# Attention, mixture of experts and feed-forward on one core: tokens of nine tiles sorted by their larger expert, first feed-forward group gathered during expert 7

### What does this kernel compute?

```python
def reference(**kwargs):
    ...
    attn_out = _attn_ref(**attn_kwargs)                    # 2 x 8 heads, 768 tokens, 64 wide, masked softmax
    x = np.ascontiguousarray(attn_out.transpose(0, 2, 1, 3)).reshape(B * S, H * D)   # 1536 tokens x 512
    x = _moe_ref(x=x, **moe_kwargs)
    return _moe2_ref(x=x, **moe2_kwargs)

def _moe_ref(x, w_gate, w_noise, noise, w1, w2):           # 8 experts, 512 -> 1024 -> 512
    noisy_logits = x @ w_gate + np.log1p(np.exp(x @ w_noise)) * noise
    top2 = np.argpartition(-noisy_logits, 2, axis=1)[:, :2]
    ...                                                    # top2_w: softmax over the two logits
    for e in range(E):
        for k in range(2):
            mask = top2[:, k] == e
            h = np.maximum(x[mask] @ w1[e], 0.0)
            out[mask] += top2_w[mask, k, None] * (h @ w2[e])

def _moe2_ref(x, w_in, w_out):                             # 512 -> 2048 -> 512
    h = x @ w_in
    g = h * (1.0 / (1.0 + np.exp(-1.702 * h)))
    return (g @ w_out).astype(np.float32)
```

### What does the change do?

1. Nine of the twelve token tiles (`SORTED`, 1152 tokens) are put into another order for the feed-forward stage: sorted by the larger of the token's two experts. The router makes the position `pos_i` of each token with two more small products and some small VectorE instructions (the gates move behind them), and a record of 8 words per token (`rec`: two slots, token number, two gates). GpSimd scatters the records to `rec_dram` with nine indexed DMAs during experts 1 and 2, and SP loads them back in sorted order as `rec_s`. Tiles 9 to 11 keep their order.
2. Group g of the sorted tiles needs only the expert tiles up to the largest expert in it. VectorE works that out (`needs`), GpSimd reads it into registers (`need`, 3 loads), and `gather_y` waits for that many tiles and not for all. With the reference's inputs, 425 of the 1152 tokens have a larger expert of 4 or less, so group 0 (384 tokens) needs 5 tiles; group 1 needs 7 and group 2 needs 8.
3. GpSimd splits chunks 0 and 2 of `w_in`, issues the six gathers of group 0, splits chunks 4 and 6, scales and adds the three token tiles itself (`first_x2`), and splits `w_out` chunk 0. The other eleven chunks (`LATE`) are split during group 0, their high parts made by ScalarE, one for each slice f. TensorE transposes the three tiles right behind the output of expert 7, into three banks.
4. Rows of the sorted groups go out by indexed scatters from GpSimd (three for each of three groups); the last group by three SP DMAs of 256 KB in place of one of 768 KB. `ys_dram` is filled in advance for tiles 6 to 14 (nine tiles, written by experts 1 to 4 of the loop) in place of tiles 8 to 14.
5. The overflow tiles are one loop on TensorE in place of nested unrolled code. No overflow tile runs with these inputs. `PREP` is 5, 9, 13. ScalarE and VectorE have group 0 unrolled ahead of their loops.

```diff
+        def filled_by(t):
+            return ((E - 2, E - 1, E), (E + 1, E + 2), (E + 3, E + 4), range(E + 5, TILES))[t] if t < 4 else ()
...
-        order = [(b, c) for b in range(E + 2) for c in range(8)]
+        order = [(b, c) for b in range(E) for c in range(8)]
+        order += [(E, 0), (E, 2), (E, 4), (E, 6), (E + 1, 0)]
+        LATE = [(E + 1, 1), (E + 1, 2), (E, 1), (E, 3), (E + 1, 3), (E, 5), (E, 7), (E + 1, 4), (E + 1, 5), (E + 1, 6), (E + 1, 7)]
+        order += LATE
...
-            for g in range(GROUPS):
-                sp.wait_ge(s_oa, LEAD + 2 * g + 2)
-                sp.wait_ge(s_od, LEAD + g + 1)
...
-                sp.dma_start(out_rows[g // half, :, g % half * GT:(g % half + 1) * GT, :], out_sb[:]).then_inc(s_out, 16)
+            for j, (s, n) in enumerate(((s_oa, 2 * GROUPS - 1), (s_od, GROUPS), (s_oa, 2 * GROUPS))):
+                sp.wait_ge(s, LEAD + n)
+                sp.dma_start(out_rows[B - 1, :, NT - GT + j, :], out_sb[:, j]).then_inc(s_rows, 16)
...
             for t in range(2, E):
                 gather_x(t)
+                if t == 2:
+                    pool.wait_ge(s_class, 1)
                 for c in range(8):
                     release(t - 2, c)
                     split_chunk(t, c)
+                    if t == 2:
+                        scatter_record(c)
+                    elif t == 3 and c < SORTED - 8:
+                        scatter_record(8 + c)
+            need = [pool.value_load(needs[0:1, g:g + 1], min_val=1, max_val=TILES) for g in range(SG)]
...
+            def gather_y(T, k_):
+                j = T % GT
+                if k_ == 0:
+                    if T == 0:
+                        pool.wait_ge(s_rec, 16)
+                        pool.wait_ge(s_fill, 16 * JB * (TILES - E + 2))
+                        pool.wait_ge(s_xT, DC * E)
+                    if j == 0:
+                        pool.wait_ge(s_ys, (need[T // GT] if T < SORTED else used) * (16 * JB) + LEAD)
...
+            def first_x2(j):
+                pool.wait_ge(s_yg[j][0], 16)
+                pool.wait_ge(s_yg[j][1], 16)
+                nc.gpsimd.tensor_tensor(yg[:, j], yg[:, j], rec_f[:, 8 * j + 3:8 * j + 5, None].to_broadcast([P, 2, DM]), ALU.mult).then_inc(s_x2a, 1)
+                pool.wait_ge(s_x2a, LEAD + j + 1)
+                nc.gpsimd.tensor_tensor(yg[:, j, 1], yg[:, j, 0], yg[:, j, 1], ALU.add).then_inc(s_x2, 1)
...
+            for n, bc in enumerate(LATE):
+                if n < 2 * GT:
+                    gather_y(GT + n // 2, n % 2)
+                split_next(*bc)
...
-            over(E)
+            with pe.If(used > E):
+                with pe.Fori(E, used) as tile:
+                    over_tile(tile)
...
+                    pe.wait_ge(s_split, split_by(E, 6))
+                if f == GC // 2:
+                    pe.wait_ge(s_split, split_by(E, 7))
...
             for j in range(GT):
-                transpose_x2(j, j, 1)
-            pe.wait_ge(s_split, LEAD + 8 * (E + 1))
+                pe.wait_ge(s_x2, LEAD + j + 1)
+                for c in range(DC):
+                    mm = nc.tensor.transpose(first_bank(j)[:, c * P:(c + 1) * P], yg[:, j, 1, c * P:(c + 1) * P], ident[:])
+                mm.then_inc(s_x2T, 1)
...
+                    if first_group and f + 1 < len(LATE):
+                        high_w(*LATE[f + 1])
...
-            for j in range(GT + 1):
-                if j < GT:
-                    act.wait_ge(s_yg[j][0], 16)
-                    scale_x2(j, j, 1)
-                if j:
-                    high_x2(0, j - 1, j - 1)
+            for j in range(GT):
+                high_x2(0, j, j, True)
+            high_w(*LATE[0])
             hidden(0, 0)
```

More of the change, by code:

```diff
@@ L92, in attention_moe_ffn @@
         noise_sb = sb("noise_sb", [P, TT, E])
-        slot_i = sb("slot_i", [P, 2, TT], I32)
         gate = sb("gate", [P, 2, TT])
@@ new lines, in _ @@
+            split_next(E, 0)
+            split_next(E, 2)
+            for T in range(GT):
+                for k_ in range(2):
+                    gather_y(T, k_)
+            split_next(E, 4)
+            split_next(E, 6)
+            for j in range(GT):
+                first_x2(j)
+            split_next(E + 1, 0)
+            for n, bc in enumerate(LATE):
+                if n < 2 * GT:
+                    gather_y(GT + n // 2, n % 2)
+                split_next(*bc)
+            for g in range(GROUPS):
+                for T in range(GT * (g + 2), min(GT * (g + 3), TT)):
+                    for k_ in range(2):
+                        gather_y(T, k_)
+                if g < SG:
+                    scatter_out(g)
@@ L729, in _ @@
             nc.tensor.matmul(psM[:, 0:TT * E], tri[:], flat, start=True, stop=True).then_inc(s_rank, 1)
+            pe.wait_ge(s_mine, 1)
+            flat = mine[:].rearrange("p e t -> p (e t)")
+            nc.tensor.matmul(psT[:, 1, 0:SORTED * E], one[:], flat, start=True, stop=True)
+            nc.tensor.matmul(psT[:, 1, 256:256 + SORTED * E], tri[:], flat, start=True, stop=True).then_inc(s_mrank, 1)
             idle_products(22)
@@ L792, in transpose_y @@
             def transpose_y(t, j):
+                if t == 0 and j == 0:
+                    pe.wait_ge(s_class, 1)
                 pe.wait_ge(s_ya, 2 * (t + 1))
@@ L1132, in rows_y @@
                 dve.wait_ge(s_ys, LEAD + 16 * JB * t)
-                at_least(dve, s_fill, 16 * JB * min(t, TILES - E))
+                at_least(dve, s_fill, 16 * JB * sum(len(filled_by(i)) for i in range(t)))
                 V.tensor_copy(y_sb[:, j], rows_bank(t, j)[0:PB]).then_inc(s_ybd, 1)
@@ L1203, in group @@
                 dve.wait_ge(s_down, LEAD + GC * g + GC)
-                dve.wait_ge(s_out, LEAD + 16 * g)
+                if not first_group:
+                    dve.wait_ge(s_out, 16 * GT * g)
                 V.tensor_copy(out_sb[:, 1], out_bank[1]).then_inc(s_od, 1)
-            for j in range(GT + 1):
-                if j < GT:
-                    dve.wait_ge(s_yg[j][1], 16)
-                    add_x2(j, j, 1)
-                if j:
-                    low_x2(0, j - 1, j - 1)
+            for j in range(GT):
+                low_x2(0, j, j, True)
             hidden(0, 0)
-            with dve.Fori(0, GROUPS - 1) as g:
+            group(0, False, True)
+            with dve.Fori(1, GROUPS - 1) as g:
                 group(g, False)
@@ L1255, in _ @@
             attention_over(act)
-            for s in (s_ys, s_x2a, s_x2hi, s_sig, s_ghi, s_oa, s_out):
+            for s in (s_ys, s_x2a, s_x2hi, s_sig, s_ghi, s_oa):
                 act.sem_inc(s, LEAD)
@@ L1313, in rows_y @@
                     act.wait_ge(s_ys, LEAD + 16 * JB * t)
-                    at_least(act, s_fill, 16 * JB * min(t, TILES - E))
+                    at_least(act, s_fill, 16 * JB * sum(len(filled_by(i)) for i in range(t)))
                     A(y_sb[:, j], rows_bank(t, j)[0:PB], ACT.Copy).then_inc(s_yba, 1)
@@ L1359, in _, with scale_x2, high_x2 @@
             over(E)
-            def scale_x2(T, j, lag=0):
-                act.wait_ge(s_x2, LEAD + T - lag)
-                A(x2a[:, j % 2], yg[:, j, 0], ACT.Copy, scale=gate[:, 0, bass.ds(T, 1)]).then_inc(s_x2a, 1)
-            def high_x2(g, T, j):
+            def scale_x2(T, j):
+                act.wait_ge(s_x2, LEAD + T)
+                A(yg[:, j, 0], yg[:, j, 0], ACT.Copy, scale=rec_f[:, bass.ds(T * 8 + 3, 1)]).then_inc(s_x2a, 1)
+            def high_x2(g, T, j, first=False):
                 act.wait_ge(s_x2T, LEAD + T + 1)
-                A(columns(x2T_hi, g & 1, j), transposed(j), ACT.Copy).then_inc(s_x2hi, 1)
+                A(columns(x2T_hi, g & 1, j), transposed(j, first), ACT.Copy).then_inc(s_x2hi, 1)
             def hidden(g, f):
```

248 lines of the change are left out of this document (167 added, 81 removed).

### Where does the old version spend its time?

One profiled execution on the slowest core, in us unless ns is written; L12 is line 12 of the kernel. 1 busy time (PEld: TensorE's weight loads), 2 busy tenths in 40 slices (PEclk: granted clock), 3 DMA queues, 4 the chain that ended last, 5 costly groups with the idle time before them and its releaser, 6 DMA issues.

```text
span 971.6 us, 13442 instructions
## 1 busy us (share of the span) xinstructions
PE 893.4 (92%) x4964; PEld 779.9 (80%) x4964; DVE 401.8 (41%) x746; ACT 402.5 (41%) x687; POOL 314.8 (32%) x199
## 2 busy tenths in 40 slices
PE   3699999999998799999999999993699999999997
PEld 2566676666665689999999999993699999999996
DVE  4577767766774612222222222211443333333322
ACT  1566676676674124343343343411222322332222
POOL 1222020000240135564655656597970010000000
PEclk8899999999999789999999999998799999999999
DMA  7445624642423123655546456455331010000000
GB/s 161 112 115 152 163 71 104 168 115 57 110 89 109 29 64 124 184 160 177 165 158 192 161 163 196 147 181 170 127 95 38 32 43 22 32 0 0 33 1 32
DMA packets 66778, 103.34 MB, mean 106 GB/s; under 512 B 31676, under 2 KB 33724, under 8 KB 66716
## 3 DMA queue, kind: packets, MB, share of 16 engines
q1 hardware_dynamic: 55216, 76.65, 27.9%
q0 software_dynamic: 4480, 13.11, 4.5%
q10 hardware_dynamic: 7020, 12.78, 3.7%
HBM read 64.57 MB, written 19.07 MB: 86 GB/s over the span
## 4 chain that ended last, share of the span: by engine, by line
PE 82%; DVE 8%; issue 3%; ACT 2%; DMA 2%; SPq 2%; POOL 1%; ACTq 0%; DVEq 0%; POOLq 0%
PE psS L770 15%; PE psS L869 14%; PE psS L884 9%; PE psS L788 7%; PE psV L656 6%; PE psT L642 5%; PE psS L631 5%; PE psV L884 5%; PE psV L788 4%; PE psM L788 4%; DVE W L938 2%; PE psM L618 2%; PE psT L801 1%; ACT probT L1240 1%; PE psM L613 1%
## 5 line engine op out<-in xcount | busy, mean ns | idle before, releaser
L480 POOL TENSOR_TENSOR W<-staged,W 128x1024 fp32r<-128x1024 f32 x80 | 191.8, 2401 | 122.8 <-ACT W L1300 117.6
L770 PE MATMUL psS<-xT_hi,W 128*128 128x416 f32 x512 | 142.2, 359 | 1.1 <-DVE xT_lo L1113 1.1
L869 PE MATMUL psS<-x2T_hi,W 128*128 (+1 forms) x512 | 134.5, 344 | 1.6 <-DVE x2T_lo L1180 1.6
L1231 ACT ACTIVATE prob<-psS,exp_arg 128x768 f32<-128x768 f32 x96 | 95.5, 994 | 37.2 <-DVE exp_arg L947 37.1
L944 DVE TENSOR_REDUCE neg_max<-psS 128x1 f32<-128x768 f32 x96 | 91.5, 953 | 45.8 <-PE psS L631 44.9
L631 PE MATMUL psS<-W 128*128 128x384 f32 x384 | 93.8, 367 | 11.4 <-DMA W<-k_hi 9.4
L1240 ACT ACTIVATE probT<-psT 128x768 f32<-128x768 f32 x96 | 78.0, 812 | 57.8 <-PE psT L642 56.1
L869 PEld LDWEIGHTS psS<-x2T_hi,W 128*128 128x128 f32 x512 | 95.1, 192 | 6.8 <-issue 2.0
L1119 DVE SCALAR_TENSOR_TENSOR hT_lo<-psS,hT_hi 128x416 fp32r<-128x416 f32 x64 | 37.9, 591 | 149.5 <-ACT hT_hi L1293 132.0
L631 PEld LDWEIGHTS psS<-W 128*128 128x128 f32 x384 | 65.1, 194 | 38.6 <-issue 34.2
L770 PEld LDWEIGHTS psS<-xT_hi,W 128*128 128x128 f32 x512 | 92.7, 188 | 2.2 <-issue 1.2
(11 more groups left out here) (221 smaller groups left out, 1397.4 us busy)
## 6 DMA issues: line engine op xcount, KB each, us to landing
staged<-in_moe_w SPq DMA_DIRECT2D x64, 512.0 KB
ys_dram<-x_sb ACTq DMA_DIRECT2D x60, 208.0 KB
W<-q_hi SPq DMA_DIRECT2D x32, 192.0 KB, 3.3
W<-k_hi SPq DMA_DIRECT2D x32, 192.0 KB, 3.7
staged<-in_moe_w_in SPq DMA_DIRECT2D x8, 512.0 KB
staged<-in_moe_w_out SPq DMA_DIRECT2D x8, 512.0 KB
q_raw<-in_q SPq DMA_DIRECT2D x16, 192.0 KB, 4.0
k_raw<-in_k SPq DMA_DIRECT2D x16, 192.0 KB, 4.2
```

The source lines that it names most:

```text
L480: nc.gpsimd.tensor_tensor(W[:, at + BLOCK:at + BLOCK + CH], staged[:, n % 2], W[:, at:at + CH].bitcast(F32), ALU.subtract).then_inc(s_spli ...
L770: mm = nc.tensor.matmul(psS[:, 0, f % 2, 0:TM], W[:, at:at + P], x[:, t % 2, c], start=c == 0 and n == 0, stop=c == DC - 1 and n == 2)
L869: mm = nc.tensor.matmul(psS[:, 0, f % 2, 0:GN], W[:, at:at + P], x[:, bass.ds(buf + c * GN, GN)], start=c == 0 and n == 0, stop=c == DC - ...
L1231: nc.scalar.activation(prob[:, o, :].rearrange("p (a c) -> p a c", a=2), psS[:, o, :, 0:HALF], ACT.Exp, bias=exp_arg[:, o, 0:1], scale=exp ...
```

### How fast was the old version?

| | us |
|---|---|
| median of 3 runs | 972.48 (972.25 to 973.07) |
| the profiled execution's own time | 973.35 |
| its span | 971.6 |
| TensorE busy | 893.4 (92%) |
| VectorE, ScalarE, GpSimd busy | 401.8, 402.5, 314.8 |

### Faster or slower?

Change in run time: -1.7%.

The changed kernel takes 956.93 us (median of 4 runs, 956.14 to 957.01), the kernel before on the same chip 972.78 (4 runs): ratio 0.983 [0.981, 0.985], 15.9 us faster, where 21.5 were forecast. The profiled execution took 957.01 us, its span is 955.1.

The account below looks back on a forecast made before the run. TensorE was taken as the bound, with one large hole (662.3 to 688.4) before the feed-forward stage. Gains 17.9 + 3.05 + 0.4 - 0.2 + 0.1 + 0.3 = 21.5 us off 973.35, less 0.87, gave 951.0; range 948.8 to 956.5.

Parts of the forecast that it names:

- the wait at 672: Before group 0's gathers: GpSimd's wait for expert 7's rows in DRAM goes, since group 0 needs only experts 0 to 4.
- ScalarE's own last DMA issues and high parts: Before the feed-forward stage: these come late next, first product up at 670.6 in place of 688.45, gain 17.9 us.
- GpSimd's whole chain: From 629.1: register loads, weight chunks, six gathers and three scalings with additions end at 666.2, bounds 664 and 669.2.
- The end: Last output DMAs: smaller pieces, two leaving before the last copy is done, gain 0.3 us, bounds -0.4 and +0.9.
- Router and fills: Router: added VectorE instructions end before TensorE's small products, +0.1 us; experts 1 to 4: more fills and scatters, 0.2 lost.
- The slower rival: Group 0's first gather waits for all tiles; first product up at 700.9, 12.5 us later, time 985; chance 0.04.
- The branch over the overflow code on ScalarE costs nothing in my sum: ScalarE ahead of group 0's high parts: branch counted at 0 us; if it cost anything, every us would count.
- The rival that named an added instruction fetch: Passage into the feed-forward stage: GpSimd or the branch late, start about 672.5, 2 us lost, time 953; chance 0.09.
- So it most likely stays up: gain 3.05: TensorE's clock before group 0: idle only 3.6 us, so first 24 products up take 4.20 us, not 7.25.
- the clock falls in the passage all the same: Rival, TensorE before group 0: too little work from 662.3 to 670.6, 3.05 us lost, time 954.1; chance 0.12.
- group 0, forecast 0.4: Feed-forward group 0: 1.45 us stall on `g_lo` goes, 1.0 given back to late chunks, net gain 0.4 us.
- The collision of VectorE and GpSimd: Group 0: the first `g_lo` can still meet a GpSimd split; 0.6 of the 1.45 us left in the sum.

Follow-up runs that it names:

- e1: The changed kernel with the overflow code, and so the branch over it, left out on all engines; 952.85 us, ratio 0.979.
- e4: The changed kernel with the gathers of every group waiting until the rows of all tiles are in DRAM; 984.08 us, ratio 1.010.
- e11: The changed kernel with ScalarE's overflow code as one loop and 12 filler products on TensorE, its branch left where it stood; 953.16 us.
- e9: The changed kernel with ScalarE's overflow code as one loop and TensorE's branch moved ahead of the transposes of expert 7's output; 953.09 us.
- e10: e9 plus 12 filler products into an unused bank on TensorE, ahead of the first product up; 951.73 us, ratio 0.978.

### Why was the prediction right and wrong?

Right: that the wait at 672 goes, that GpSimd is not what comes late next, that ScalarE's own last DMA issues and high parts are (once the branches are gone, e1), and the time of GpSimd's whole chain (665.48 against 666.2). The passage without the branches is 7.5 us, where the sum has 8.3: the mechanism and the size of that term hold. The end came as summed (0.35 against 0.3). Router and fills are too small to be read: expert 7 ended 0.3 us later than before (662.60 against 662.27) where 0.1 was forecast, but in the profiled executions of the other runs, which change nothing ahead of it on TensorE, that point lies anywhere from 661.3 to 663.7. The slower rival did not occur since the first gather could start at 639.85, and e4 shows that its mechanism was right and its price of 12.5 us some 3 too high.

Wrong, first: "The branch over the overflow code on ScalarE costs nothing in my sum". It costs 3.95 us where it stands, and 2.0 of the passage as long as TensorE's stands beside it. For TensorE's own branch the sum has no term at all: it lets the transposes of group 0 follow at 665.43, and they started at 668.40. The two cost 3.2 to 4.0 us together (11.47 against 8.3 forecast, or 7.51 measured). The support for it was that GpSimd's instructions follow each other at 629.1 across the same branch. But the branch was reached at 626.7, while the split of 626.71 to 629.11 was still executing. That row can't tell a free branch from a hidden one of up to 2.4 us. TensorE's branch of 3309 ns stands in the trace of before, inside the hole. The rival that named an added instruction fetch had the mechanism, with 2 us as its price.

Wrong, second: "So it most likely stays up: gain 3.05". The measured gain is 0.25. The argument, that the clock was still 1.00 in the window that ends at 670 before, with TensorE idle from 665.43, would have allowed 3.6 us of idle time; the clock fell in the changed kernel between 668 and 670, with 2.66 us of idle time behind it, and in e1 before the 3.1 us of idle time were over. The window that ends at 670 before was read as a promise for any gap as long; it was one instance. How idle time and the thin work of the transposes share in the fall stays open. What the runs show is that the clock fell in each of the kernels without filler (24 products in 6.3 to 7.2 us) and in none of the three with it (4.2 to 4.5). The rival "the clock falls in the passage all the same" said this. Its price, 3.05, fits the 24 products (2.8 lost), but the sum had the gain too high even for a clock that stays up: in the kernels with filler 0.45 us of waiting follows the 24 products, and some 2 us are kept. The page "TensorE: Matmul & The Clock Gate" of the Trainium skill, section "Why this matters for your kernels", says that idle gaps between bursts take the clock down. By that rule, the kernels without filler agree, and e11 shows a gap of 2.31 us that did not do it.

In the time the two are 3.4 us of start (17.8 forecast for the whole row of the table, 14.38 measured) and 2.8 of clock.

Too low: group 0, forecast 0.4, measured 1.52. The eleven late chunks held nothing up: `g_lo` takes 0.56 us in nearly every slice of group 0 and never over 0.77, and no load paced a slice. These 1.1 us set off part of the rest: 3.4 + 2.8 - 1.1 is 5.1 of the 5.2 us between 21.5 and the 16.34 of the profiled executions. The median took the last 0.8: the profiled execution lay 0.87 above the median before, and lies only 0.08 above it after. The collision of VectorE and GpSimd, for which 0.6 us stood in the sum, did not come in group 0, nor the wait for the second half of `w_in`, for which 0.4 stood there.

### What carries over to other kernels?

When a wait of 25 us goes, list everything that ran inside it for free on each engine, branches and register instructions of the sequencers too: a jump over a long piece of code costs 3 to 4 us in the first hole that is too short for it, and nothing where the engine's queued work is still executing, so put it there, or make the code it jumps over short. Where TensorE idles for two or three microseconds between stages, a dozen products into an unused bank may return as much as another shortening of the gap (here 2.8 us on the next 24 products and 1.4 on the whole, e9 against e10; the early branch gave 1.4 too). Measure the whole: what comes behind the faster products can take part of the gain back. A row that shows two instructions back to back across a branch proves only that the sequencer got there early.

### What did the runs show of the hardware that was not expected?

- A taken branch over a tile's code takes 3.3 to 3.9 us on TensorE (3309, 3332, 3343, 3343, 3655, 3706, 3778, 3794 and 3867 ns in nine kernels), beside two packets of the kind "instruction" on DMA queue q8, and some 4.0 us on ScalarE where seven tiles' code lies under it, where its row says 50 ns and the rest reads as "issue". Over a few dozen instructions it takes 0.23 us on TensorE, and on ScalarE it leaves no mark.
- One copy or seven under the branch makes no difference on TensorE (3655 and 3706 ns); on ScalarE one copy left no mark and seven cost 4 us; where between them the cost begins isn't shown.
- TensorE's sequencer ran 3.1 us ahead of the end of expert 7's last product in e9 and in e10.
- A DMA of 256 KB landed in 2.3 us where one of 768 KB took 3.2 and one of 192 KB, issued elsewhere under more traffic, 3.3.
